# Attention pieces at two places of a pair of MLP chunks, with fewer and larger attention loads

**Profile.** The page is one execution under the profiler, slowest core; times in us unless marked ns, Lnnn a source line. Parts: engine busy times, 40 slices in busy tenths (PEclk is TensorE's granted clock), DMA queues, the critical chain, the costliest instruction groups (busy, mean ns, idle before and its releaser), DMA issues. The chain is left out here.

```text
span 1080.1 us, 17308 instructions
## 1 busy us (share of the span) xinstructions
PE 995.0 (92%) x5952; PEld 892.2 (83%) x5952; DVE 471.3 (44%) x1190; ACT 389.5 (36%) x957; POOL 316.4 (29%) x343
## 2 busy tenths in 40 slices
PE   3539999999999999999998878999999999999995
PEld 2428888888888898898897867989898989999994
DVE  2414544454355445544335235564535353636220
ACT  2525544344454443444343203332323242414120
POOL 2425630003003002002225231324343443434342
PEclk9759999999999999999999899999999999999998
DMA  3344522224224323112123133544635354545311
GB/s 93 96 96 100 130 76 63 54 61 129 71 79 127 82 50 100 42 31 88 40 69 130 49 125 99 154 144 130 182 105 178 102 174 122 156 133 148 112 51 63
DMA packets 169962, 108.96 MB, mean 101 GB/s; under 512 B 106636, under 2 KB 144524, under 8 KB 169872
## 3 DMA queue, kind: packets, MB, share of 16 engines
q1 hardware_dynamic: 131792, 68.37, 23.2%
q0 software_dynamic: 9280, 28.62, 7.6%
q10 hardware_dynamic: 28800, 10.83, 4.3%
HBM read 82.75 MB, written 27.10 MB: 102 GB/s over the span
## 5 line engine op out<-in xcount | busy, mean ns | idle before, releaser
L1539 PE MATMUL bank<-xe,W 128*128 128x320 f32 (+2 forms) x1536 | 233.6, 314 | 14.8 <-DVE xe L1165 10.8
L1539 PEld LDWEIGHTS bank<-xe,W 128*128 128x128 f32 x1536 | 231.2, 192 | 17.3 <-issue 12.3
L1415 PE MATMUL bank<-xs,W 128*128 128x384 f32 x1152 | 224.9, 343 | 8.5 <-DMA wg<-moe_w_noise 8.5
L1432 PE MATMUL bank<-W,gs 128*128 128x512 f32 x864 | 224.7, 405 | 3.0 <-DVE gs L1047 3.0
L1553 PE MATMUL bank<-W,he 128*128 128x512 f32 x960 | 220.0, 390 | 1.6 <-DVE y_sb L1186 1.6
L1553 PEld LDWEIGHTS bank<-W,he 128*128 128x128 f32 x960 | 179.6, 188 | 39.2 <-DVE y_sb L1186 2.4
L1415 PEld LDWEIGHTS bank<-xs,W 128*128 128x128 f32 x1152 | 199.2, 190 | 10.1 <-DMA wg<-moe_w_noise 8.9
L1432 PEld LDWEIGHTS bank<-W,gs 128*128 128x128 f32 x864 | 156.8, 189 | 36.7 <-DVE gs L1047 3.5
L584 POOL TENSOR_TENSOR prob<-prob,rden 128x384 f32<-128x384 f32 x48 | 39.8, 829 | 355.3 <-DVE rden L1024 355.3
L853 ACT ACTIVATE he<-bank 128x640 fp32r<-128x640 f32 (+2 forms) x72 | 46.2, 645 | 245.6 <-PE bank L1539 242.8
L614 POOL TENSOR_TENSOR W<-raw,W 128x512 fp32r<-128x512 f32 x72 | 93.6, 1303 | 135.4 <-ACT W L816 135.3
(11 more groups left out here) (151 smaller groups left out, 838.3 us busy)
## 6 DMA issues: line engine op xcount, KB each, us to landing
raw<-moe_w SPq DMA_DIRECT2D x128, 256.0 KB, 2.7
xg<-x_by_expert ACTq DMA_DIRECT2D x160, 64.0 KB, 2.5
v_win<-v SPq DMA_DIRECT2D x160, 48.0 KB, 2.2
k_raw<-k SPq DMA_DIRECT2D x160, 32.0 KB, 1.9
q_raw<-q SPq DMA_DIRECT2D x96, 48.0 KB, 1.9
out<-zeros SPq DMA_DIRECT2D x12, 384.0 KB
raw<-moe_w_in SPq DMA_DIRECT2D x16, 256.0 KB, 3.3
raw<-moe_w_out SPq DMA_DIRECT2D x16, 256.0 KB, 3.0
```

Source lines behind the costliest of these rows:

```text
L1415: ins = nc.tensor.matmul(h_ps[c % 2][:, 0:TG], w_in_s[:, wl, c, d], xs[g % 2][:, xl, d], start=(d == 0 and wl + xl == 0), stop=(d == DC - ...
L1432: ins = nc.tensor.matmul(y_ps[t][:], gs[c % 2][:, gl, t * P:(t + 1) * P], w_out_s[:, wl, c], start=(c == 0 and gl + wl == 0), stop=(c == F ...
L1539: ins = nc.tensor.matmul(hb_ps[u % 2][:, at_b * 512:at_b * 512 + c1 - c0], w1_s[:, wl, f // DC, d, f % DC * P:(f % DC + 1) * P], xe[e % 2] ...
```

**Timings so far.**

| what | value |
|---|---|
| median time of 3 runs | 1083.91 us (1081.68 to 1084.46) |
| time of the profiled execution | 1081.98 us |
| its span | 1080.1 us |
| TensorE matmul busy | 995.0 us (92%) |
| VectorE busy | 471.3 us (44%) |
| ScalarE busy | 389.5 us (36%) |
| GpSimd busy | 316.4 us (29%) |
| mean DMA rate | 101 GB/s |
| matmul busy, 0 to 20, 20 to 40, 40 to 60, 60 to 80 us | 5.51, 10.18, 11.26, 4.83 us |
| granted TensorE clock in these | 1.00, 1.00, 0.52, 0.50 of full |
| matmul busy and clock, 100 to 480 us | 380 of 380 us, 1.00 |

**Reference program.**

```python
# q, k, v: (4, 8, 576, 64); moe w_in (512, 2048), w_out (2048, 512)
# moe2: w_gate, w_noise (512, 8), noise (2304, 8), w1 (8, 512, 1024), w2 (8, 1024, 512)
scores = scale * q @ k.T                    # kept where 0 <= query - key < 64
attn = softmax(scores) @ v                  # then heads side by side: x is (2304, 512)
h = x @ w_in
x = (h * sigmoid(1.702 * h)) @ w_out
noisy = x @ w_gate + log1p(exp(x @ w_noise)) * noise
# the two highest experts of each token, weights by softmax over the two
out[mask] += weight * (relu(x[mask] @ w1[e]) @ w2[e])
```

**Change tried.** Attention data is loaded in fewer transfers. The q of two steps (four heads) comes in two transfers, where each step had two; k comes in two per step and v in three, where each had four. The k and v of the first steps are issued by ScalarE's queue. Ten weight blocks are loaded and six split in the start-up, in place of twelve and eight, and their split stands at the front of the start-up loop. The gate weights and the noise are loaded at the end of group 0, and the wait for them moves from the start of the MLP to the first `logits`. In the stream of TensorE the attention pieces stand together: `attend` and `turn_qk` after the `down` of an even chunk, `turn_p` and `score` after the `down` of an odd one. After the start-up the turned probabilities use bank 5 in place of 6, the turned x2 bank 6, and waits, the routing pieces and the order on ScalarE and VectorE follow.

```diff
-BEGUN = 8
+BEGUN = 6
...
-    q_v = q.rearrange("b (c two) (g t p) d -> b c two g p t d", two=2, g=GROUPS, p=TP)
+    q_v = q.rearrange("b h (g t p) d -> b g t p h d", g=GROUPS, p=TP)
...
-        q_raw = [row(f"q_raw{i}", [TP, 2, P]) for i in range(2)]
+        q_raw = [row(f"q_raw{i}", [TP, 2, 2 * P]) for i in range(2)]
...
-            return banks[3 + n % 2 if in_startup(n) else 6]
+            return banks[3 + n % 2 if in_startup(n) else 5]
...
-            return banks[6 if g == LAST - 1 and t == 1 else 5]
+            return banks[6 if g < LAST - 1 or t == 1 else 5]
+        def by_head(ap):
+            return ap[:].rearrange("p t (h d) -> p t h d", h=2)
+        def load_q(eng, duo):
+            b, g, c = step_of(2 * duo)
+            after(eng, qk_turned, 2 * duo - 2)
+            for t in range(2):
+                eng.dma_start(q_raw[duo % 2][:, t].rearrange("p (h d) -> p h d", h=4), q_v[b, g, t][:, 2 * c:2 * c + 4]).then_inc(q_loaded[duo % 2], 16)
+        def load_k(eng, n):
+            b, g, c = step_of(n)
+            par, start = n % 2, g * AG
+            after(eng, qk_turned, n - 1)
+            for t in range(2):
+                first_row = start - QB + t * P
+                skipped = QB if first_row < 0 else 0
+                eng.dma_start(by_head(k_raw[par])[skipped:P, t], k_v[b, c, :, first_row + skipped:first_row + P].rearrange("h p d -> p h d")).then_inc(k_loaded[par], 16)
+        def load_v(eng, n):
+            b, g, c = step_of(n)
+            par, start = n % 2, g * AG
+            after(eng, attended, n - 1)
+            for w in range(GB):
+                first_row = start + (w - 1) * QB
+                skipped = QB if first_row < 0 else 0
+                eng.dma_start(v_win[par][skipped:P, w], v_v[b, c, :, first_row + skipped:first_row + P].rearrange("h p d -> p h d")).then_inc(v_loaded[par], 16)
...
-            load_qk(0)
-            load_qk(1)
-            load_v(0)
+            load_q(sp, 0)
+            load_q(sp, 1)
             load_w(0)
             load_w(1)
-            load_qk(2)
-            load_v(1)
+            load_k(sp, 2)
+            load_v(sp, 1)
             load_w(2)
             load_w(3)
             for i in range(PER_GROUP + LEAD):
                 if i < PER_GROUP + 1:
-                    load_qk(i + 3)
+                    if i % 2 == 0:
+                        load_q(sp, i // 2 + 2)
+                    load_k(sp, i + 3)
                 if i >= 3:
-                    load_v(i - 1)
-                if i >= 2:
+                    load_v(sp, i - 1)
+                if 2 <= i < BEGUN + 2:
                     load_w(i + 2)
-            load_v(PER_GROUP + 1)
-            for k in range(DC):
-                rows_k = slice(k * Q, (k + 1) * Q)
-                sp.dma_start(wg[rows_k, :, 0:E], w_gate.rearrange("(k c i) e -> k i c e", k=DC, c=DC)[k]).then_inc(wg_loaded, 16)
-                sp.dma_start(wg[rows_k, :, E:LG], w_noise.rearrange("(k c i) e -> k i c e", k=DC, c=DC)[k]).then_inc(wg_loaded, 16)
-            sp.dma_start(noise_sb[:], noise.rearrange("(t p) e -> p t e", p=P)).then_inc(noise_loaded, 16)
...
-                    load_qk(m + 4)
+                    load_k(sp, m + 4)
+                if m % 2 and m + 5 < STEPS:
+                    load_q(sp, (m + 5) // 2)
                 if m + 2 < STEPS:
-                    load_v(m + 2)
+                    load_v(sp, m + 2)
...
+                    if pair == PER_GROUP - 1:
+                        for k in range(DC):
...
-                if n >= 1:
-                    low_of_weights(n - 1)
+                if n < BEGUN:
+                    low_of_weights(n)
...
+            load_k(act, 0)
+            load_k(act, 1)
+            load_v(act, 0)
+            nc.scalar.preload_act_table_set("exp_and_others")
...
-                if n >= LEAD:
-                    high_of_weights(n - 2)
+                if n < BEGUN:
+                    high_of_weights(n)
...
-                    if routed and g < LAST and c in (4, 6, 8):
-                        copy_x2T(g - 1, c // 2 - 2)
                     if even and m + 1 < STEPS:
                         exps(m + 1)
-                    if c == 1:
-                        if m + 1 < STEPS:
-                            copy_pT(m + 1)
-                        if routed:
-                            copy_y(g - 1, 0)
-                            copy_y(g - 1, 2)
+                    if c == 1 and routed:
+                        copy_y(g - 1, 0)
+                        copy_y(g - 1, 2)
                     act.wait_ge(hidden, n + 1)
                     after(act, g_low, n - 1)
                     nc.scalar.activation(gate[c % 2][:], h_ps[c % 2][:, 0:TG], ACT.Tanh, scale=0.851).then_inc(tanhed, 1)
-                    if even and m < STEPS:
-                        high_of_o(m)
-                    if not even and c > 1 and m + 1 < STEPS:
-                        copy_pT(m + 1)
                     if g == 0:
                         for j in (BEGUN + 2 * c, BEGUN + 2 * c + 1):
                             if j < MB:
                                 high_of_weights(j)
                     high_of_gate(n, c)
+                    if even and m < STEPS:
+                        high_of_o(m)
                     if even and m + 2 < STEPS:
                         copy_k(m + 2)
+                    if routed and g < LAST and c in (2, 4, 6):
+                        copy_x2T(g - 1, c // 2 - 1)
+                    if not even and m + 1 < STEPS:
+                        copy_pT(m + 1)
...
-                    if even and m < STEPS:
-                        low_of_o(m)
                     if g > 0:
                         for routing_step in (CLOSE if g == LAST else SPREAD).get(c, ()):
                             routing_step(g - 1)
                     low_of_gate(n, c)
                     if even and m + 2 < STEPS:
                         copy_q(m + 2)
+                    if even and m < STEPS:
+                        low_of_o(m)
...
-            def turn_qk(n, x2_turns=0):
-                pe.wait_ge(q_loaded[n % 2], n // 2 * 32 + 32)
-                pe.wait_ge(k_loaded[n % 2], n // 2 * 64 + 64)
-                done = n - 1 if n < PER_GROUP + LEAD else n
-                after(pe, k_copied, done)
-                after(pe, q_copied, done)
-                after(pe, x2T_copied, x2_turns)
+            def turn_qk(n):
+                duo = n // 2
+                pe.wait_ge(q_loaded[duo % 2], duo // 2 * 32 + 32)
+                pe.wait_ge(k_loaded[n % 2], n // 2 * 32 + 32)
...
+                after(pe, k_copied, n - 1)
+                if n >= PER_GROUP + LEAD:
+                    pe.wait_ge(p_copied, n - 1)
...
-            def score(n):
+            def score(n, x2_turns=0):
                 pe.wait_ge(k_copied, n + 1)
-                pe.wait_ge(q_copied, n + 1)
                 if n < PER_GROUP + LEAD:
                     after(pe, masked, n - 1)
                 else:
-                    pe.wait_ge(p_copied, n)
+                    pe.wait_ge(masked, n)
+                    after(pe, x2T_copied, x2_turns)
                 for b in range(GB):
                     ins = nc.tensor.matmul(s_bank(n)[:, b * P:(b + 1) * P], qT[n % 2][:, b].rearrange("c h q -> c (h q)"),
                                            kT[n % 2][:, b * QB:b * QB + P], start=True, stop=True)
@@ -1373,14 +1385,13 @@
                 if in_startup(n):
                     after(pe, p_copied, n - 1)
                 else:
-                    pe.wait_ge(masked, n + 1)
-                    pe.wait_ge(p_copied, n)
+                    pe.wait_ge(k_copied, n + 1 if n == PER_GROUP else min(n + 2, STEPS))
...
+                pe.wait_ge(wg_loaded, 2 * DC * 16)
...
-                    if c == 1 and m + 1 < STEPS:
-                        turn_p(m + 1)
                     up(g, c, n)
-                    if even and m < STEPS:
-                        if g > 0:
-                            logits_read(g - 1, c)
-                        attend(m)
-                    if not even and c > 1 and m + 1 < STEPS:
-                        turn_p(m + 1)
                     if c == 0 and g > 0:
                         down(n - 1, FC - 1, g - 1)
                     if c >= 2:
                         down(n - 2, c - 2, g)
-                    if m + 2 < STEPS:
-                        if even:
-                            turn_qk(m + 2, (g - 1) * GT + max(0, min(GT, c // 2 - 1)))
-                        else:
-                            score(m + 2)
-                    if 0 < g < LAST:
-                        if c in (3, 5, 7):
-                            turn_x2(g - 1, c // 2 - 1, m + 3)
-                        if c in (4, 6, 8):
-                            pe.wait_ge(xs_low, m + 1)
-                            logits(g - 1, c // 2 - 2)
-                        if c == 12:
-                            pe.wait_ge(xs_low, m + 1)
-                            ranks(g - 1)
```

(62 more changed lines are left out.)

**Effect.** Run time went down by 3.7%.

The changed kernel takes 1042.76 us (median of 4 runs, 1042.53 to 1043.93) against 1083.80 us before: a ratio of 0.9627, 95% interval 0.961 to 0.9643, or 41.0 us less.

What follows compares the result with a forecast made beforehand. The prediction took SyncE's issue time to bound the start-up and TensorE's own stream the MLP from 100 to 480 us. 28 us and 8 us make 36 us, so 1084 becomes 1048 us, between 1036 and 1062 us.

Steps and rivals of the forecast that it cites:

- the start-up: Before the first `up`: seven issues in place of eleven, about 4.2 us a step, first `up` near 53 us; gives 28 us.
- the closer pieces: MLP, 100 to 480 us: two places in place of four save about 0.2 us a pair over 40 pairs, 8 us.
- the next limit: Start-up steps: the softmax chain allows roughly 3.9 us a step, or 4.5 us at the low clock.
- The wait for the gate weights: Before the first `up`: the 8.47 us wait goes as those loads leave the queue ahead of the MLP; part of the 28 us.
- a wait of TensorE once in every pair: MLP: 1.0 us over 40 pairs, with larger transfers no faster in all and only the gate weights' 8 us won: about 1116 us.
- Larger transfers: Attention loads: transfers with more rows may issue more slowly; one of the things setting the range's upper end.
- six split weight blocks: Start of the MLP: six blocks ready instead of eight, GpSimd's split must keep up in group 0; helps set the upper end.

**Why the prediction was right.**

The forecast was 1048 us with a range of 1036 to 1062, and 1042.8 us was measured. The mechanism held, and both terms were off in size, in opposite directions: the start-up gave more, the closer pieces gave about half. That the sum came out near is in part luck.

**Main cause: issues on one queue.** The start-up was bound by SyncE's issue queue: eleven issues a step, most of 0.43 to 0.65 us each, 6.2 to 6.8 us in all. The change issues seven, in 3.6 us where nothing held them up. With only the old transfers of q, k and v put back into the changed kernel, the time went from 1042.8 to 1065.0 us, so they are worth 22 us of the 41; in the traces 17.9 us of it stand at the end of the first MLP group, and 2.4 us came late, in instructions that are the same. The bytes were the same too. What counted was how long the queue took to ask for them: fewer issues, and for v shorter ones, 0.47 us at the median in place of 0.61. How much each of the two gave was not separated.

**Start-up: 28 us forecast, 31.1 us in the traces.** The prediction put the first `up` at 53 us, from ten steps at 4.2 to 4.5 us and 4 to 6 us of tail; it came at 49.7 us. The mean pace was well placed, 4.35 us between `turn_p` of neighbouring steps, but it is a mean of 4.81 us a step while `score` took 1.49 us, as at the low clock, where 4.5 had been forecast, and of 3.84 us where it took 0.83. The 4.2 us were worked out for the queue, which needs 3.6; what sets the pace now is what the prediction had named as the next limit: `turn_p` waits 9.9 us in all for GpSimd, the end of the softmax chain. That cutting the issues further would bring little here follows from these rows; no run tests it. The forecast missed the early part: at its pace `turn_qk` of step 3 would have come at 18 to 19 us; it came at 13.84 us, where it had come at 23.11.

**The wait for the gate weights: 8.5 us, taken as a part of the 28.** Moving those loads alone in the kernel before brought the first `up` 7.9 us earlier and the time down by 6.1 us. So the loads ahead of a wait were a delay, not a mask for something else that was late. The single effects on the first `up` do not add up to 31.1 us: 16.2 for the transfers, 7.9 for the gate loads, 1.3 for the first k and v loads on ScalarE's queue. The remaining 5.7 us were not separated; two weight blocks fewer and their earlier split lie in them. One candidate stands in the traces: before, SyncE's queue stood still for 3.1 us from 27.45 us, until GpSimd's split freed a weight buffer, and in the changed kernel such waits come to 0.2 us. The prediction did not count it.

**The closer pieces: 8 us forecast, 4 to 5 us measured.** This is the term that was mis-sized. The prediction said that a pair of chunks loses half of its switches between wide blocks and pieces, about 0.2 us. The wide blocks did gain just that: two ups and two downs of a pair took 8.63 us in place of 8.82. But the pieces themselves grew from 1.63 to 1.77 us: turning the probabilities took 0.32 us from its start to the next block's when `score` follows, and 0.24 when a `down` follows, and turning q and k 0.36 in place of 0.31. In a pair without routing 0.05 us were left, over a whole group with routing 0.8 us, and 1.3 in the fifth. With only the order changed in the kernel before, the time fell by 4.9 us and groups 0 to 4 by 5.2 us. With only the order put back in the changed kernel, the time grew by 7.8 us, those groups by 5.3 us and the rest in the last group and the experts, whose instructions the order does not touch. In both, 1.3 to 1.4 us of the groups' part are idle time of TensorE before the third `up`, so 3.8 us are left for the steady stream.

**What the term left out: the clock.** The MLP stage was 8.0 us shorter in the traces, which fits the forecast of 8 by accident. Some 5.2 us come with the order of the pieces. Another 1.3 us lie in group 0, whose first `up` took 2.35 us in place of 4.21, and 1.5 us in the last group, whose instructions are unchanged. Before, the granted clock was 0.50, the lower of the two levels (1.2 GHz), from 60 to 80 us, while matmuls were busy 4.83 of 20 us, and the MLP began at that level. After, it was 0.53 from 42 to 49 us, and the first `up` ran at the full one. The Trainium skill, in "TensorE: Matmul & The Clock Gate" (Part 1: The HAM clock gate), says that the throttled state is the default and that activity releases it; the trace agrees, with an `up` of 4.21 us behind 8.5 us of idle and of 2.35 us behind a stretch without idle from 45.92 us on.

**What was feared did not come.** The forecast named a wait of TensorE once in every pair as the way to a slower kernel. Matmuls fill 380 of 380 us from 100 to 480 us in the changed kernel too. Larger transfers did not in general issue more slowly: those of v with 64 KB took 0.47 us at the median, and those of 48 KB 0.61 before; for k it was 0.47 (64 KB) against 0.45 (32 KB). Single ones were held up, by up to 2 us. Starting the MLP with six split weight blocks in place of eight cost no wait on weights: in its first 20 us TensorE waited 0.9 us for ScalarE's copy of k and 0.4 us for v, where it had waited 1.3 us for GpSimd and 0.5 us for ScalarE.

**What to carry to other kernels.**

Where a stage has an engine idle and one queue issuing without a gap, count the issues of a step, not its bytes: seven transfers in place of eleven, with the same bytes, were worth 18 to 22 us here. Then look for the next limit at once, since the pace only falls to that (here 3.84 us a step, which the softmax chain takes). A saving in the switches of one block has to be checked on the neighbour: narrow pieces put side by side gave back 0.14 of the 0.19 us that the wide blocks won. Loads that nothing needs soon should not stand in a queue ahead of a stage's last wait.

**What the runs showed of the hardware.**

The same stream of instructions differs from run to run by its clock late in the kernel. The last MLP group up to the first expert `up` took 77.9 us in the changed kernel at a granted clock of 1.00, and 81.0 us with the first loads on the other queue, at 0.96. With the gate loads alone moved late it was 81.0 us too. A difference of 3 us between two single traces is thus no evidence for a change behind the stage that it touches; the marks of groups were equal to 0.02 us between kernels of the same order (87.09 us apart, or 87.88).

The granted clock that the profile prints for the start does not fit the durations. In the changed kernel:

```profile
16.00:31.00 15.00, 11.42 (x67) 9.43 (x66) 6.91 (x23) 8.67 (x31) 6.18 (x6) 1.00 0.49 117
31.00:42.00 11.00, 6.48 (x69) 5.12 (x69) 7.16 (x24) 7.00 (x27) 4.93 (x5) 1.00 0.63 156
42.00:49.00 7.00, 5.21 (x48) 4.57 (x48) 2.11 (x8) 2.65 (x11) 2.61 (x10) 0.53 0.58 138
```

`score` took 1.49 us in the first stretch and 0.83 us in the second, with 1.00 printed for both, and 1.49 us again at 46.62 us, in the third, at 0.53. By its durations the start of the trace was at the low level.

An issue can be held up. Two k transfers took 2.89 us to issue at 29.66 us in the changed kernel, one of them 2.42, and the two one step before took 0.99 us. Nothing in the runs shows by what.
